# Value rows of batch 0 loaded once, and the first MLP normalisation moved one slot earlier, in an attention and MLP kernel

## What was changed

In batch 0 each value row is fetched once. The tiles of even chunks, one row of tile -1 and the last 63 rows of tile 7 come from memory; the other eight halves of the odd tiles are copied from the neighbouring even tiles by GpSimd. For a copy to stay on its own partitions, the odd tiles hold their two halves of 64 keys in swapped order, in all batches; the mask is rolled to match and the scores of odd chunks read the two halves of the keys swapped. Batches 1 to 3 still load every half from memory, as before, and start doing so only once tile n-4's values are applied, where before n-5's were enough. Some first loads change places: the short last value tile, the mirror indices and the channel table come after the loads of q and k of tile 8 and 9, the sequence table after tile 7. GpSimd splits the sequence table between its copies.

At the other end of attention the statistics, the square root and the scale of the first block go one slot sooner, `un` is made by VectorE where GpSimd made it, and ScalarE touches Exp after the square root. TensorE takes `channels(LAST - 1, 0)` and the first two flips before the transposes of the last probabilities, and the flips use two banks.

```diff
+    for t, chunk in enumerate(A_CHUNK):
+        odd_rows = P if len(chunk) == 1 else WIN
+        mask[:odd_rows, t] = np.roll(mask[:odd_rows, t], WIN, axis=-1)
...
+        V_COPIED = 1
+        V_DIRECT = (2, 1, 1, 1, 2)
+        V_HALVES = [[(2 * t - 1, WIN * h, WIN * (2 * t - h) + 1, WIN) for h in (0, 1) if 0 <= 2 * t - h < H]
+                    for t in (0, 1, 2, 3, 4)]
+
+        def v_loaded(eng, b, t):
+            eng.wait_ge(v_set[t], 16 * (V_DIRECT[t] * (b + 1) + len(V_HALVES[t]) * max(b + 1 - V_COPIED, 0)))
...
             def load_v(n):
 
                 b, t = divmod(n, NT)
-                need(sp, att_ready, n - NT + 1)
-                for i in A_CHUNK[t]:
-                    lo = WIN * i + 1
-                    for at, rows in {-1: ((WIN - 1, 1), (WIN, WIN)), 7: ((0, 112), (112, 15))}.get(i, ((0, P),)):
-                        sp.dma_start(v_in[i][at:at + rows, :, 0:D],
-                                     v[b, :, lo + at:lo + at + rows, :].rearrange("h s d -> s h d")).then_inc(v_set[t], 16)
+                need(sp, att_ready, n - 3 if b >= 1 else 0)
+                direct = ((0, 0, 1, P), (-1, P - 1, 0, 1)), ((2, 0, 2 * WIN + 1, P),), ((4, 0, 4 * WIN + 1, P),), \
+                    ((6, 0, 6 * WIN + 1, P),), ((7, 0, 8 * WIN + 1, 48), (7, 48, 8 * WIN + 49, 15))
+                for i, at, lo, rows in direct[t] + (tuple(V_HALVES[t]) if b >= V_COPIED else ()):
+                    sp.dma_start(v_in[i][at:at + rows, :, 0:D],
+                                 v[b, :, lo:lo + rows, :].rearrange("h s d -> s h d")).then_inc(v_set[t], 16)
...
             load_qk(3)
+            load_qk(4)
             sp.wait_ge(cleared, 1)
             load_v(0)
-            load_qk(4)
             load_v(1)
             load_qk(5)
             load_v(2)
-            sp.dma_start(seq_raw[:, :, :, :], dft_seq_d).then_inc(seq_in, 16)
             load_qk(6)
             load_v(3)
             load_qk(7)
-            load_v(4)
-            sp.dma_start(mirror[:, :, :], mirror_d).then_inc(mirror_set, 16)
-            sp.dma_start(ch_raw[:, :, :], dft_ch_d).then_inc(ch_in, 16)
+            sp.dma_start(seq_raw[:, :, :, :], dft_seq_d).then_inc(seq_in, 16)
             for n in range(TILES):
                 b, t = divmod(n, NT)
                 if b >= 2 and t in (1, 2, 3):
@@ -396,6 +405,11 @@
                     load_qk(n + 8)
                 if NT <= n + 3 < TILES:
                     load_v(n + 3)
+                if n == 0:
+                    load_v(4)
+                if n == 1:
+                    sp.dma_start(mirror[:, :, :], mirror_d).then_inc(mirror_set, 16)
+                    sp.dma_start(ch_raw[:, :, :], dft_ch_d).then_inc(ch_in, 16)
...
-            pool.wait_ge(seq_in, 16)
-            for j in range(KT):
-                split(seq_raw[:, j, :, :], seqh[:, j, :, :], seql[:, j, :, :], tables_ready)
+            def copy_v(n):
+
+                b, t = divmod(n, NT)
+                v_loaded(pool, b, t)
+                need(pool, tables_ready, n - 2)
+                for i, at, lo, rows in V_HALVES[t]:
+                    src = v_in[i - 1 if at else i + 1]
+                    pool.tensor_copy(v_in[i][at:at + rows, :, 0:D], src[at:at + rows, :, 0:D]).then_inc(v_copied, 1)
+                pool.wait_ge(v_copied, H * b + (1, 3, 5, 7, 8)[t])
+
+            for t in range(NT):
+                copy_v(t)
+                if t >= 2:
+                    if t == 2:
+                        pool.wait_ge(seq_in, 16)
+                    split(seq_raw[:, t - 2, :, :], seqh[:, t - 2, :, :], seql[:, t - 2, :, :], tables_ready)
...
-                if n == TILES - 1:
-                    for s_ in range(SUB):
-                        if s_ == 0:
-                            pool.wait_ge(mC["ln"], 2 * SUB + 5)
-                        if s_ == 2:
-                            pool.wait_ge(mC["unT_ready"], 1)
-                        pool.tensor_scalar(un[:, s_ % 2, :], ub[0][:, s_, :], st[:, s_, 6:7], st[:, s_, 10:11],
-                                           ALU.subtract, ALU.mult).then_inc(mC["un_ready"], 1)
...
-                            last = mm(ps[to, r, P * pair:P * pair + P], lhs, kT[part, pair, at:at + P], start=True, stop=True)
+                            rhs = kT[part, pair, at:at + P].rearrange("d (c k) -> d c k", k=WIN)
+                            last = mm(ps[to, r, P * pair:P * pair + P].rearrange("q (c k) -> q c k", k=WIN), lhs,
+                                      rhs[:, ::-1, :] if i % 2 else rhs, start=True, stop=True)
...
-                pe.wait_ge(v_set[t], (48, 32, 16, 32, 48)[t] * (b + 1))
+                v_loaded(pe, b, t)
+                if b < V_COPIED:
+                    pe.wait_ge(v_copied, H * b + (1, 3, 5, 7, 8)[t])
...
                 if n == TILES - 1:
-                    flip(mC, 0, 0, 1, bank=2)
+                    channels(LAST - 1, 0)
+                    flip(mC, 0, 0, 0, bank=2, banks=2)
+                    flip(mC, 0, 0, 1, bank=7, banks=2)
...
-                if n == TILES - 2:
-                    flip(mC, 0, 0, 0, bank=2)
-            channels(LAST - 1, 0)
-            flip(mC, 0, 0, 2, bank=2)
+            flip(mC, 0, 0, 2, bank=2, banks=2)
             values(TILES - 1)
...
+                if n == TILES - 2:
+                    y_high(b - 1, 4)
                 probs(n + 1)
-                if n == TILES - 3:
-                    deviation(0, 0)
...
+                if n == TILES - 4:
+                    deviation(0, 0)
+                    act.activation(st[:, 0, 12:13], mask[:, 0, 0:1], ACT.Exp)
                 if t == 2 and b >= 1:
                     y_high(b - 1, 2)
-                if t == 3 and b >= 1:
+                if t == 3 and 1 <= b < LAST:
                     y_high(b - 1, 4)
...
             flip_hi(act, mC, 0, 0, 0, bank=2)
-            flip_hi(act, mC, 0, 0, 1, bank=2)
+            flip_hi(act, mC, 0, 0, 1, bank=7)
             copy_probs(TILES - 1)
+            flip_hi(act, mC, 0, 0, 2, bank=2)
             z_sine(LAST - 1, 0)
             eo_high(LAST, 2)
-            flip_hi(act, mC, 0, 0, 2, bank=2)
...
-                if n == TILES - 4:
+                    if b >= 1:
+                        eo_low(b, 2)
+                if n == TILES - 5:
                     prepare(0, 0, 0)
                     prepare(0, 0, 1)
-                if n == TILES - 3:
+                if n == TILES - 4:
                     prepare(0, 0, 2)
                     prepare(0, 0, 3)
                 if n == TILES - 2:
-                    prepare(0, 0, 5)
+                    scale(0, 0)
+                    normal(0, 0, 0)
+                    normal(0, 0, 1)
             y_low(LAST - 1, 4)
             normalise(TILES - 2)
+            normal(0, 0, 2)
             flip_lo(mC, 0, 0, 0, bank=2)
-            flip_lo(mC, 0, 0, 1, bank=2)
+            flip_lo(mC, 0, 0, 1, bank=7)
             odd(LAST, 1)
+            flip_lo(mC, 0, 0, 2, bank=2)
+            combine(LAST - 1, 0)
             eo_low(LAST, 2)
-            combine(LAST - 1, 0)
-            flip_lo(mC, 0, 0, 2, bank=2)
             normalise(TILES - 1)
             odd(LAST, 0)
```

More of the change, by code:

```diff
@@ L205, in build @@
         v_set = [sem(f"v_set{t}") for t in range(NT)]
+        v_copied = sem("v_copied")
         q_flipped = sem("q_flipped")
@@ L1339, in _ @@
                     odd(b - 1, 0)
+                    if b == 1:
+                        eo_low(0, 2)
                 if t == 2 and b >= 1:
@@ L1345, in _ @@
                     odd(b, 1)
-                    eo_low(b, 2)
-                if n == TILES - 4:
+                    if b >= 1:
+                        eo_low(b, 2)
+                if n == TILES - 5:
                     prepare(0, 0, 0)
                     prepare(0, 0, 1)
-                if n == TILES - 3:
+                if n == TILES - 4:
                     prepare(0, 0, 2)
```

## The program it belongs to

```python
# windowed attention: each query sees itself and the 63 keys before it
scores = q @ k.T / sqrt(64), masked to 0 <= i - j < 64
x = softmax(scores) @ v                       # laid out as (4, 576, 512)
# first mixer
u = x + real(fft(fft(x, axis=1), axis=2))
un = (u - mean(u)) / sqrt(var(u) + 1e-6)      # over the 512 channels
x = u + relu(un @ w_ch1) @ w_ch2              # 512 -> 2048 -> 512
# second mixer
u = x + transpose(relu(transpose(x) @ w_tok1) @ w_tok2)   # 576 -> 256 -> 576
out = u + relu(u @ w_ch1b) @ w_ch2b           # 512 -> 1536 -> 512
```

## Baseline

| | |
|---|---|
| median of 3 runs | 958.07 us (954.95 to 961.29) |
| profiled execution | 957.75 us, span 955.9 us |
| TensorE busy | 919.8 us, 96% of the span |
| VectorE, ScalarE, GpSimd busy | 34%, 24%, 19% |
| memory traffic | 75.49 MB in the span, 12.91 MB of it in the first 60 us |

### One profiled run, no edit

How to read it: one execution, slowest core, us unless ns; L and a number is a source line. 1 busy time by engine, 2 the same in 40 slices (tenths; PEclk the granted TensorE clock), 3 DMA queues, 4 the chain that set the end, 5 groups by cost and what they waited for, 6 DMA issues and landing times.

```text
span 955.9 us, 14503 instructions
## 1 busy us (share of the span) xinstructions
PE 919.8 (96%) x5778; PEld 823.5 (86%) x5778; DVE 326.9 (34%) x587; ACT 231.7 (24%) x536; POOL 177.8 (19%) x195
## 2 busy tenths in 40 slices
PE   7689997999999999999999999999999999999997
PEld 6578876989998998989999998879899999998996
DVE  5578795336222222222222222551222222221211
ACT  4577773223111111111111111211111111111110
POOL 0345667756000000000000594000000000000000
PEclk9899997999999999999999999999999999999999
DMA  9998636041100100100101544861010101010000
GB/s 203 225 206 194 167 91 203 29 165 56 67 1 1 67 1 1 67 1 23 44 1 49 173 128 153 261 216 34 1 67 1 66 0 66 0 66 1 34 1 34
DMA packets 113357, 75.49 MB, mean 79 GB/s; under 512 B 75856, under 2 KB 90896, under 8 KB 113300
## 3 DMA queue, kind: packets, MB, share of 16 engines
q1 hardware_dynamic: 112660, 72.59, 27.4%
q0 software_dynamic: 640, 2.10, 0.6%
HBM read 55.78 MB, written 18.88 MB: 78 GB/s over the span
## 4 chain that ended last, share of the span: by engine, by line
PE 88%; DVE 3%; DMA 3%; SPq 3%; issue 2%; ACT 1%; POOL 0%; DVEq 0%; ACTq 0%
PE ps L657 27%; PE ps L659 26%; PE ps L658 26%; PE ps L749 2%; PE ps L682 2%; PE ps L702 2%; PE ps L725 2%; PE ps L736 1%; SPq L359 1%; DMA yd<-x_out 1%; DMA u_out<-yd 1%; SPq L349 1%; PE ps L665 1%; DMA k_in<-in_k 1%; DMA ubE<-u_out 1%
## 5 line engine op out<-in xcount | busy, mean ns | idle before, releaser
L1391 DVE SCALAR_TENSOR_TENSOR hl<-ps,hh 128x384 fp32r<-128x384 f32 x168 | 93.7, 557 | 428.1 <-ACT hh L1110 428.1
L657 PE MATMUL ps<-unh,w1h 128*128 128x384 f32 x672 | 229.3, 341 | 1.5 <-DVE unl L1306 1.4
L659 PE MATMUL ps<-unh,w1l 128*128 128x384 f32 x672 | 226.3, 337 | 0.0
L658 PE MATMUL ps<-unl,w1h 128*128 128x384 f32 x672 | 225.7, 336 | 0.0
L1110 ACT ACTIVATE hh<-ps 128x384 fp32r<-128x384 f32 x168 | 82.7, 492 | 518.2 <-PE ps L659 518.2
L659 PE MATMUL ps<-w2h,hl 128*128 128x512 f32 x504 | 199.3, 395 | 0.0
L658 PE MATMUL ps<-w2l,hh 128*128 128x512 f32 x504 | 198.9, 395 | 0.0
L657 PE MATMUL ps<-w2h,hh 128*128 128x512 f32 x504 | 195.9, 389 | 0.0
L657 PEld LDWEIGHTS ps<-unh,w1h 128*128 128x128 f32 x672 | 126.3, 188 | 8.1 <-issue 1.9
L658 PEld LDWEIGHTS ps<-unl,w1h 128*128 128x128 f32 x672 | 126.3, 188 | 5.0
L659 PEld LDWEIGHTS ps<-unh,w1l 128*128 128x128 f32 x672 | 126.1, 188 | 0.0
(11 more groups left out here) (126 smaller groups left out, 905.1 us busy)
## 6 DMA issues: line engine op xcount, KB each, us to landing
w_raw<-in_moe_w_ch SPq DMA_DIRECT2D x56, 256.0 KB, 4.0
v_in<-in_v SPq DMA_DIRECT2D x28, 256.0 KB, 4.7
xt<-x_out SPq DMA_DIRECT2D x20, 256.0 KB, 3.5
ub<-u_mid SPq DMA_DIRECT2D x6, 768.0 KB, 4.6
x_out<-ub SPq DMA_DIRECT2D x6, 768.0 KB, 3.6
q_in<-in_q SPq DMA_DIRECT2D x16, 256.0 KB, 4.8
k_in<-in_k SPq DMA_DIRECT2D x16, 256.0 KB, 5.5
yd<-x_out SPq DMA_DIRECT2D x16, 256.0 KB, 3.7
```

The lines of the kernel that those rows point to most:

```text
L657: mm(out_, lhs[0], rhs[0], start=first, stop=False)
L658: mm(out_, lhs[0], rhs[1], start=False, stop=False)
L659: return mm(out_, lhs[1], rhs[0], start=False, stop=last)
L1391: nc.vector.scalar_tensor_tensor(hl_[:, j % 2, :], ps[:, j % 2, 0:BLK], 0.0, hh_[:, j % 2, :].bitcast(F32), ALU.max, ALU.subtract)\
```

## Timing with the edit

Run time went down by 1.4%.

The changed kernel takes 945.02 us (median of 4 runs, 943.84 to 948.16); the kernel before takes 959.0 us beside it. The ratio is 0.9864, with a 95% interval of 0.9821 to 0.9906. The profiled execution has a span of 942.5 us, 13.4 us less than before.

The account below looks back on a forecast made before the run. The prediction took TensorE to bound the kernel, at 96% of the span. From 958 us it took 5 for waits at the start, 1 for the clock and 5 at the end: 947 us, range 940 to 954 us.

Parts of the forecast that it names:

- the bytes were the limit: Start of attention: full DMA queues make TensorE wait 8.6 us for k; 1.05 MB fewer are worth 4.7 us.
- The size of the start: Start of attention: most of the 8.6 us wait for k goes, counted as 5 us, plus 1 us for the clock.
- GpSimd has room for the eight copies: Start of attention, batch 0: GpSimd can take the eight half-tile copies of values; no time was set against them.
- the way to end slower: Attention: late copied values, in-order queues held up, VectorE delaying last tiles; 3 us more, 961 us; slower by over 1%: 0.04.
- The end: the size of the waits: End of attention: TensorE's waits of 3.7, 1.9 and 1.4 us, 7.0 together, give 5 us back.
- the rows made a slot sooner: End of attention: earlier normalised rows, with two banks and the channel transform as filler, bring 5 us of 7.0 back.
- The rest shifts forward whole: MLPs and mixing: bound by matmuls the change does not touch, so they move earlier with no gain or loss.

## Afterwards

### Why the prediction was right, and where steps of it were wrong

The forecast was 947 us, faster, from 5 us of waits and 1 us of clock at the start and 5 us of waits at the end. Measured were 945.0 us, a ratio of 0.9864, inside the range of 940 to 954 us. The main cause of the gain is that TensorE stood idle less at both ends of attention, with less time at half clock for it: of the 13.4 us that the profiled span lost, 8.8 us are idle time of TensorE and 4.6 us are the same matmuls running faster. The change's start alone (values copied, new order of loads) took 952.8 us against 959.3, the end alone 952.7, each 0.6% less; together 1.4%.

**The start: the bytes were the limit. Right.** The forecast said that full DMA queues held up k, and that 1.05 MB fewer are worth 4.7 us (1.05 MB at 226 GB/s are 4.6 us). The waits for k fell from 8.6 to 1.3 us. With all value halves of batch 0 loaded from memory again, and the new order of loads kept, the kernel took 952.4 us, and with the old order too 952.7 us. With the copies kept and the old order of loads it took 945.3 us. So the bytes made the gain and the order none.

**The size of the start, 5 us of waits and 1 us of clock: right on average.** The profiled start gained 7.4 us, 5.8 us of idle time and 1.7 us of busy time. That execution was the luckiest of four with the same start: tile 8 came at 54.9, 57.2, 57.7 and 59.6 us, and at 62.4 and 64.4 us in two kernels with all the loads in the old order. The means differ by 6.1 us, and the start's part of the change alone made the kernel 6.5 us faster. The four executions differ in TensorE's idle time up to tile 8, 12.8 to 14.7 us, and in how long the clock was low, 3.4 us to 10.2 us. In three of them TensorE waited 1.0 to 1.3 us for a copy of GpSimd. With the bytes back the kernel was 7.2 us slower than with the copies and the old order, more than the bytes' own time: a store was issued late, at 91 us, and through it VectorE waited 4.7 us and TensorE 2.9 us. This surplus may be owed in part to the change's later loads of values from batch 1 on, which leave the queue less slack; that was not taken apart.

**"GpSimd has room for the eight copies": nearly.** A copy of 64 x 512 takes 0.61 us, 4.9 us for all. But they stand in line with the splits of the sequence table, which the change loads later, and GpSimd waited 8.6 us for the table before it could copy tile 3's values. Of the way to end slower that the forecast named, copies that delay values, this is the part that came: 1.0 to 1.3 us of TensorE in three executions, which the gain outweighed.

**The end: the size of the waits. Right, 5 us forecast and 4.9 measured, but for another reason than the one given.** The waits for the normalised rows, the flip bank and the last low part fell from 7.0 to 2.2 us.

**The step that failed: the reason given for them, "the rows made a slot sooner".** The scale is not made sooner: its last instruction ends 7.4 us after the scores of tile 19 start before the change, 7.8 us after. Only the statistics and the square root moved, and that cost 1.2 us, because VectorE's statistics (1.27 us for two) now stand ahead of the mask of tile 17, and TensorE's transposes wait for that mask. (That the earlier statistics could hold up an in-order queue, the forecast had among its ways to end slower.) What shortened the waits is the rest of the change's end: TensorE's new order, its second bank and ScalarE's earlier work together, and the faster engine less. Before, the first flip stood ahead of tile 18's values, so TensorE waited 3.7 us for the rows, and VectorE's normalisation of tile 18, ahead of the flip's low part, waited in turn. Now the values and the channel transform run while the rows are made, and two banks let both flips go at once. With GpSimd making the rows as slowly and as late as before, the stretch to the MLP took 16.1 us; with VectorE making them but the channel transform put back, 16.5 us; with both 14.85 us, before 22.9. In the kernels with 16.1 and 16.5 us, TensorE's waits add up to no more than in the changed kernel, and the excess came with 3.4 us of low clock. These are single profiled executions, and the kernel times, 947.9, 946.8 and 945.0 us, do not resolve the differences. Each half hides most of what the other leaves. The flips' place behind the values, the second bank and ScalarE's earlier work were kept in both, so they were not taken apart. ScalarE's part may matter: before, two loads of its function table, 1.28 us each, fell between the scores of tile 19 and their exponentials, and the last copy that the channel transform needs came 9.4 us after those scores. After, the table loads are over before the scores, and the copy comes 5.8 us after them.

**The term that was left out: the clock at the end.** The stretch became 8.1 us shorter, of which waits are 4.9 us. The other 3.2 us are the clock, as the same 174 matmuls were busy for 15.9 us before and 12.7 us after: before, it fell to the 1.2 GHz level for 10.2 us, from within the 3.7 us wait on, with 6.6 us of matmuls in it, half of which is 3.3 us. The forecast read the windows at the start for their clock and not those at the end.

**The rest shifts forward whole. Right but for 0.9 us.** From the first MLP matmul to the end 13.4 of 14.3 us are kept. The one wait that TensorE has after 165 us, for the second MLP's first block, was 1.1 us before and 2.0 after; it was 1.3 to 1.9 us in the six other profiles, so it is not the change's alone to explain, and which part is chance stays open. Two misses of the forecast, 1.2 us lost in a slot and 0.9 later, thus took back 2.1 of the 3.2 us that the clock gave, so that the sum came within 2 us partly because misses offset each other.

### What to carry to other kernels

Cost an idle stretch of TensorE by its length and by the clock after it: read the granted clock just behind each wait that a change removes. Ahead of a wait that cannot be shortened, put independent matmuls, and put last in the queue what waits for another engine; a faster engine for the same rows gave 1.3 us here in one profiled execution, and either remedy alone left little for the other. Where the DMA engines are full, count bytes before the order of the loads, and look for a store behind those loads that comes late much further on.

### What the runs showed of the hardware

- The scaling of a 128 x 512 tile by two per-row numbers took 2.07 us on GpSimd and 0.54 to 1.38 us on VectorE (mean 0.59 us over 18). The Trainium skill, page "GPSIMD Engine Reference", section "Engine selection", calls operations with one input roughly line-rate on GpSimd; for this one the measurement differs.
- The same code at the start of attention had its clock at half for 3.4 to 10.2 us in four executions, and reached tile 8 over a spread of 4.7 us. A profile of one execution sizes such a stretch only that well.
